# Two q products on VectorE, three first updates scaled by ScalarE, and low parts held behind the gathers' issue

**Profiler page.** One profiled execution on the slowest core, in us unless ns is written; L12 is line 12 of the kernel. 1 busy time (PEld: TensorE's weight loads), 2 busy tenths in 40 slices (PEclk: granted clock), 3 DMA queues, 4 the chain that ended last, 5 costly groups with the idle time before them and its releaser, 6 DMA issues.

```text
span 837.5 us, 16455 instructions
## 1 busy us (share of the span) xinstructions
PE 812.2 (97%) x6005; PEld 776.8 (93%) x6005; DVE 507.9 (61%) x1143; ACT 299.9 (36%) x607; POOL 243.6 (29%) x276
## 2 busy tenths in 40 slices
PE   9999994899999999999999999999999999999996
PEld 5888883699999999999999999999999999999996
DVE  9999997847554755475546554655466556642432
ACT  2566652432343234322432333233323332333221
POOL 4322211588713041304130414050405040504001
PEclk9999996899999999999999999999999999999999
DMA  8898853402300230023002300230023002300000
GB/s 297 282 317 297 293 167 103 158 1 76 104 28 1 75 104 19 9 75 103 19 9 75 103 19 9 75 103 19 9 75 103 19 9 74 93 21 19 1 1 32
DMA packets 25921, 71.18 MB, mean 85 GB/s; under 512 B 3824, under 2 KB 10480, under 8 KB 25888
## 3 DMA queue, kind: packets, MB, share of 16 engines
q1 hardware_dynamic: 19296, 56.41, 20.7%
q0 software_dynamic: 3136, 9.64, 3.6%
q10 hardware_dynamic: 3456, 4.72, 1.5%
HBM read 61.32 MB, written 9.44 MB: 84 GB/s over the span
## 4 chain that ended last, share of the span: by engine, by line
PE 80%; DVE 2%; issue 1%; DMA 0%; POOL 0%; POOLq 0%; ACT 0%; DVEq 0%; ACTq 0%
PE ps_up L1998 48%; PE ps_acc L1998 30%; PE ps_turn_again L1199 1%; PE ps_turn L2004 1%; DMA x_tok<-x_rows,slot_token 0%; PE ps_turn_again L988 0%; PE ps_turn_again L1225 0%; PE ps_up L2004 0%; DVE quick_at_row L1051 0%; DVE quick_at_row L901 0%; POOL out L1792 0%; POOL x_tok L1829 0%; POOLq L590 0%; DVE x_low L1982 0%; DVE h_low L1931 0%
## 5 line engine op out<-in xcount | busy, mean ns | idle before, releaser
L1998 PE MATMUL ps_up<-z_high,gated_high 128*128 128x384 f32 x576 | 195.6, 340 | 0.0
L1769 POOL TENSOR_TENSOR w_low<-w_raw,w_high 128x384 fp32r<-128x384 f32 x124 | 122.5, 1014 | 243.2 <-ACT w_high L1858 242.7
L1998 PE MATMUL ps_up<-z_low,gated_high 128*128 128x384 f32 x576 | 192.6, 334 | 0.0
L1998 PE MATMUL ps_up<-z_high,gated_low 128*128 128x384 f32 x576 | 192.5, 334 | 0.0
L1998 PEld LDWEIGHTS ps_up<-z_high,gated_high 128*128 128x128 f32 x576 | 108.4, 188 | 0.0
L1998 PEld LDWEIGHTS ps_up<-z_low,gated_high 128*128 128x128 f32 x576 | 108.1, 188 | 0.2
L1998 PEld LDWEIGHTS ps_up<-z_high,gated_low 128*128 128x128 f32 x576 | 108.3, 188 | 0.0
L1942 DVE TENSOR_TENSOR act_out<-ps_up,act_out 128x384 f32<-128x384 f32 x96 | 53.4, 557 | 86.0 <-ACT act_out L1874 84.3
L1877 ACT CAST u_high<-ps_up 128x384 fp32r<-128x384 f32 x95 | 45.8, 482 | 166.3 <-DVE ps_up L1946 166.3
L1998 PE MATMUL ps_acc<-gated_high,u_high 128*128 128x384 f32 x285 | 95.9, 336 | 0.0
L1874 ACT ACTIVATE act_out<-ps_up 128x384 f32<-128x384 f32 x96 | 47.3, 492 | 135.6 <-PE ps_up L1998 127.8
(11 more groups left out here) (258 smaller groups left out, 1421.8 us busy)
## 6 DMA issues: line engine op xcount, KB each, us to landing
w_raw<-in_experts SPq DMA_DIRECT2D x64, 384.0 KB, 3.1
qka_in<-in_qka SPq DMA_DIRECT2D x22, 770.5 KB, 5.9
gated_raw<-in_gated SPq DMA_DIRECT2D x12, 576.0 KB, 5.8
v_in<-in_v SPq DMA_DIRECT2D x24, 192.0 KB, 5.7
x_rows<-y_rows ACTq DMA_DIRECT2D x24, 192.0 KB, 4.0
qka_in<-in_qka SPq DMA_DIRECT2D x2, 512.0 KB, 4.6
qka_in<-in_qka SPq DMA_DIRECT2D x2, 258.5 KB, 3.4
out<-o_tok,to_rows POOLq DMA_INDIRECT x24
```

Of the source, the lines that this page charges most:

```text
L1769: part = pool.tensor_tensor(w.low[:, m % RING, cols], w.raw[:, m % RING, cols], w.high[:, m % RING, cols].bitcast(F32), ALU.subtract)
L1998: mm = pe.matmul(acc, lhs[a], rhs[b], start=(first and i == 0), stop=(last and i == 2))
```

**Old kernel.**

- time, median of 3: 838.55 us (838.34 to 839.05)
- profiled execution: time, span: 839.43 us, 837.5 us
- busy, PE / DVE / ACT / POOL: 97% / 61% / 36% / 29%
- chain that ended last: PE, DVE, issue: 80%, 2%, 1%
- granted clock of PE, 0 to 129.6 us: 1.00
- granted clock of PE, 134.2 to 150 us: 0.50
- granted clock of PE, 150 to 155 us, after 155 us: 0.57, 1.00
- PE busy, 45 to 106 us: 61.00 of 61.00 us
- reverse scan of unit 2 (14.39 us) on DVE: 1.22 us
- issue of the first and second gather (149.71, 151.07 us) on POOL: 1.06, 0.96 us
- table at the end of `choose`, DVE, 158.75 to 159.90 us: 1.15 us
- third `h_low` of the third expert on DVE; first product that reads it: 333.51 us; 335.87 us

**Computes.**

```python
# attention, batch 4, heads 8, sequence 768, head_dim 48
for t in range(S):
    state = alpha[:, :, t, :, None] * state + einsum('bhd,bhe->bhde', k[:, :, t], v[:, :, t])
    y[:, :, t] = einsum('bhd,bhde->bhe', q[:, :, t], state)
# experts: N 3072 tokens, D 384, E 8, F 1024; (token, expert) pairs in order of falling logit
logits = x @ w_gate
for idx in argsort(-logits.flatten()):
    ...   # the token goes to the expert if it is still free and the expert has room (N // E)
out[mask_e] = maximum(x[mask_e] @ w1[e], 0) @ w2[e]
# gated layer, d_ff 1536
g = x @ w_gate2
out = (g * sigmoid(g) * (x @ w_val)) @ w_out
```

**Patch.** VectorE makes the q products of units 0 and 1, and GpSimd starts at unit 2. The states of units 0 to 2 are no longer set to zero and added to; ScalarE scales the update out of PSUM straight into the state. Warming products are cut in the head (22 to 18, 10 to 4) and ahead of the turned tiles (6, 4, 3 to 6, 2, 1). The last product with the gate goes ahead of the first counts. VectorE waits, before its two first low parts, for a memset that stands behind the three gathers' issue on GpSimd, and it makes them between the x parts. Four operations at the end of `choose` move to step `s == 1` of the next phase.

```diff
--- before.py
+++ after.py
@@ -28,9 +28,9 @@
 PAIRS = H // 2
 HALF = 64
 DECAY_UNIT = 2.0 ** 40
-WARMUPS = 22
-FILL = (8, 10)
-WARM_TURNS = (6, 4, 3)
+WARMUPS = 18
+FILL = (8, 4)
+WARM_TURNS = (6, 2, 1)
 SEG = P + 1
 ALPHA_AT = 2 * PAIRS * P
 QKA = ALPHA_AT + PAIRS * SEG + 1
@@ -179,9 +179,8 @@
             dve.wait_ge(zeroed, 1)
             dve.memset(decay_starts[:, :, 0:1], DECAY_UNIT).then_inc(zeroed, 1)
             dve.memset(undecay_starts[:], 0.0).then_inc(zeroed, 1)
-            for b in range(B):
-                dve.memset(state[b][:], 0.0).then_inc(zeroed, 1)
-            dve.wait_ge(zeroed, B + 3)
+            dve.memset(state[B - 1][:], 0.0).then_inc(zeroed, 1)
+            dve.wait_ge(zeroed, 4)
 
             def decays(u):
 
@@ -205,6 +204,11 @@
                     dve.wait_ge(undecay_ready, u)
                 dve.reciprocal(undecay_starts[:, :, 0], decay[b][:, ::-1, P]).then_inc(ends_ready, 1)
 
+            def first_scale_q(u):
+
+                dve.wait_ge(*((qk0_in, 16), (qka_loaded[1], 16))[u])
+                dve.tensor_tensor(q_dec[u][:], part(u, 0), decay[u][:, :, 1:SEG], ALU.mult).then_inc(q_ready, 1)
+
             def undecays(u):
 
                 if u >= 2:
@@ -262,13 +266,14 @@
             for u in range(2):
                 decays(u)
                 undecays(u)
+                first_scale_q(u)
             for u in range(UNITS):
                 if u + 2 < UNITS:
                     decays(u + 2)
                 if u == 0:
                     dve.wait_ge(mask_in, 16)
                 mask_scores(u // B, u % B)
-                if 1 <= u <= UNITS - B:
+                if B <= u <= UNITS - B:
                     advance((u - 1) // B, (u - 1) % B)
                 if u + 2 < UNITS:
                     undecays(u + 2)
@@ -300,15 +305,11 @@
 
                     pool.wait_ge(y_cols_ready, u - 3)
                 pool.wait_ge(decay_ready, u + 1)
-                if u == 0:
-                    pool.wait_ge(qk0_in, 16)
-                if u == 1:
-                    pool.wait_ge(qka_loaded[1], 16)
                 pool.tensor_tensor(q_dec[u % B][:], part(u, 0), decay[u % B][:, :, 1:SEG], ALU.mult).then_inc(q_ready, 1)
 
             pool.memset(zeros[:].bitcast(F32), 0.0).then_inc(wide_zeroed, 1)
             quick.set_up(pool)
-            for u in range(UNITS):
+            for u in range(2, UNITS):
                 scale_q(u)
                 if u == B - 1:
                     quick.set_up_tables(pool)
@@ -359,9 +360,22 @@
                     scaled = act.mul(state[b][:, a, :], state[b][:, a, :], ends[j % 2][:, a:a + 1])
                 scaled.then_inc(state_ready, 1)
 
+            def first_state(j):
+
+                act.wait_ge(ends_scaled, j + 1)
+                act.wait_ge(update_ready, j + 1)
+                for a in range(PAIRS):
+                    scaled = act.mul(state[j][:, a, :], ps_state[:, a * D:(a + 1) * D], ends[j % 2][:, a:a + 1])
+                scaled.then_inc(state_added, 1)
+                act.wait_ge(state_added, j + 1)
+                act.sem_inc(state_ready, 1)
+
             def step(i, j, first=False, ahead=True, split_after={1: 0, 3: 1}, scaled=True, to_scale=True):
                 if scaled and not first:
-                    state_scale(i, j - 1)
+                    if isinstance(i, int) and i == 0:
+                        first_state(j - 1)
+                    else:
+                        state_scale(i, j - 1)
                 y_cols_copy(i, j)
                 if not first:
                     y_copy(i, j - 1)
@@ -519,11 +533,11 @@
                     quick.spread_ends(pe)
                 step(CH - 1, j, ahead=(j < 2), keys=False, updated=False, ends=(j == B - 2))
             half = CH * B // 2
-            quick.count_first(pe, 1, [t for t in range(half) if t % CH < CH - 1])
             pe.wait_ge(y_cols_copied, UNITS)
 
             pe.wait_ge(k_tok_ready, UNITS - B + 2)
             gate_and_turn(CH - 1, B - 1, last_turned_out)
+            quick.count_first(pe, 1, [t for t in range(half) if t % CH < CH - 1])
             quick.count_first(pe, 2, [t for t in range(half, TILES) if t % CH < CH - 1])
             quick.count_first(pe, 3, range(CH - 1, TILES - 1, CH))
             quick.count_first(pe, 4, [TILES - 1])
@@ -1098,6 +1112,7 @@
                                    self.expert_numbers.unsqueeze(1).broadcast_to(te), ALU.mult))
             link(dve.tensor_reduce(self.number, self.numbered, AX_X, ALU.add))
         if s == 1:
+            self.lay_phase_cuts(dve)
             for of, into in ((o.best, self.slot_best), (self.number, self.slot_number)):
                 link(dve.tensor_tensor(self.held_part, self.held, of.unsqueeze(1).broadcast_to(by_slot), ALU.mult))
                 link(dve.tensor_reduce(into, self.held_part, AX_X, ALU.add))
@@ -1178,9 +1193,13 @@
         link(dve.tensor_reduce(best, self.limited[:], AX_X, ALU.max))
         link(dve.tensor_tensor(best, best, self.free_cap[:], ALU.min))
         link(dve.tensor_tensor(self.choice[:], self.limited[:], best.unsqueeze(2).broadcast_to(te), ALU.is_equal))
+
+    def lay_phase_cuts(self, dve):
+
+        link = lambda ins: self.link(dve, ins)
+        fine = [P, FINE_ROUNDS, FINE_CUTS - 1]
         link(dve.tensor_tensor(self.width[:], self.base[:], self.low_apart, ALU.subtract))
         link(dve.tensor_scalar(self.fine_step, self.fine_scale[:], self.width[:, 0:1], None, ALU.mult))
-        fine = [P, FINE_ROUNDS, FINE_CUTS - 1]
         link(dve.tensor_tensor(self.fine_cuts[:], self.numbers[:, 1:FINE_CUTS].unsqueeze(1).broadcast_to(fine),
                                self.fine_step.unsqueeze(2).broadcast_to(fine), ALU.mult))
         link(dve.tensor_copy(self.base[:], self.low_apart))
@@ -1687,6 +1706,7 @@
         o_copied = sem("o_copied")
         last_o_copied = sem("last_o_copied")
         gathers_begun = sem("gathers_begun")
+        first_gathers_begun = sem("first_gathers_begun")
         loads_begun = sem("loads_begun")
         stores_begun = sem("stores_begun")
 
@@ -1829,6 +1849,7 @@
                     pool.indirect_dma_start(
                         out=x_tok[:, t, :], out_offset=None, in_=x_rows,
                         in_offset=bass.IndirectOffsetOnAxis(ap=slot_token[:, t:t + 1], axis=0)).then_inc(first_rows[t], 16)
+                pool.memset(quick.row_zero[:], 0).then_inc(first_gathers_begun, 1)
                 pool.sem_inc(rows_known, 1)
                 for m in range(FIRST_LOWS, RING):
                     pool.wait_ge(w_low_ready, m)
@@ -1972,9 +1993,9 @@
                 quick.first_list_vector(dve)
                 quick.first_settle_vector(dve)
                 quick.keep_apart(dve)
-                for m in range(FIRST_LOWS):
-                    first_low(m)
+                dve.wait_ge(first_gathers_begun, 1)
                 for t in range(T3 - 1):
+                    first_low(t)
                     dve.wait_ge(first_high_ready, t + 1)
                     dve.tensor_tensor(by_tile(x_low, t), by_k(ps_acc[t]), by_tile(x_high, t).bitcast(F32), ALU.subtract)
                 for k in range(K1):
```

**Outcome.** New time over old: 0.9971, so close to no change.

The changed kernel takes 836.22 us (median of 11 runs, 835.97 to 836.52), the kernel before 838.65 us beside it (11 runs, 838.34 to 839.05): 2.43 us less, ratio 0.9971, interval 0.9963 to 0.9978. The prediction was 837.2 us with a range of 836.2 to 838.4, so the time lies inside the range by 0.02 us, at its very edge.

A forecast was written before the change was run, and what follows sets the result against it. VectorE was taken to pace the head, with the gap behind attention limited separately by the third gather and first h_low. Savings of 0.8 + 0.35 + 0.2 = 1.35 us gave 837.2 us, range 836.2 to 838.4.

The forecast's parts named there:

- three terms: Savings forecast: 0.8 us in the head, 0.35 us around the third gather, 0.2 us at the first h_low.
- in the head VectorE sets the pace: Head: TensorE last waits for unit 4's masked scores, at 32.92 us; what that wait loses goes through to attention's end.
- removing three state updates: Head: three state updates of 0.35 us leave VectorE; overlapping their neighbours, they give 0.25 each, 0.75 us together.
- the two q products on VectorE: Head: 1.38 us added and 1.67 removed, but the first product waits for data too, so only 0.1 us is counted.
- ScalarE finishes each scaling just before the next update wants the PSUM bank: Head: ScalarE, waiting much of this time, has each scaling done just before the next update needs the bank.
- cutting warming products matters nothing: Head: the removed warm-up products leave holes that VectorE bounds anyway; no saving of their own.
- the third gather's issue falls from 1.64 to 1.0 us: Gap: with low parts held back, rows land 0.6 us earlier; low parts between x parts give 0.25 back: 0.35 us.
- moving the phase's table: Gap: the table out of the way of the first h_low removes TensorE's 0.18 us wait, counted as 0.2 us.
- the table ahead of the third h_low: Experts: the table comes back ahead of the third h_low, which has 1.8 us of slack and needs 1.15.
- the moved gate product: Last gate product moved ahead of the counts: saves nothing, since VectorE's comparisons bound there.
- the strongest way to slower: First transposes: four fewer warming products, clock rises some 4 us later, 839.3 us; slower by over 0.2% given 0.08.

**Why the prediction came out at the edge of its range.**

The main cause of the result: the kernel took 2.43 us less because two waits in series were shortened, VectorE's queue in the first 32 us of attention (with the head's change alone 1.28 us less) and the path from the third gather to the first expert's products (with that half alone 1.18 us less). What follows runs on a saturated TensorE (busy for 668.00 of the 668.00 us from 157 to 825) and so keeps the gain. The prediction had these mechanisms and their signs; it forecast 1.35 us, of which three terms were too small by about 0.3 us each. All three missed in the same direction. That the time still fell into the range, by 0.02 us, is luck.

- Said: in the head VectorE sets the pace, and what the masked scores of unit 4 gain goes through. Held. TensorE starts on them at 31.76 us instead of 32.92, and the attention is over 1.16 us earlier.
- Said: removing three state updates of 0.35 us gives 0.25 each, 0.75 us. Held, by the trace: from the masked scores of unit 1 to those of unit 4 VectorE needs 13.24 us instead of 13.98. It was not tested alone.
- Said: the two q products on VectorE add 1.38 us and remove 1.67, and as the first one waits for data too, they give 0.1 us. This step failed in size, the largest miss in the head. The products add 0.60 us each to the queue, since neighbours overlap, and not 0.69; the two operations that GpSimd's products held lose 0.79 and 0.87 us; and the first product did not wait for data, as it starts 0.61 us behind the key product before it. By the trace the third decay scan starts at 11.44 instead of 11.85 us, 0.41 us earlier; with the q products put back on GpSimd the kernel lost 0.46 us. There GpSimd's product started at 5.01 us and the reverse scan at 5.18, and the scan took 2.10 us instead of 1.23; in the kernel before both started at 4.96, and GpSimd's product took 2.20 instead of 1.18. The Trainium skill, in "SBUF — State Buffer", section "SBUF: two separate sides", calls the port pair that the two engines share an exclusive lock: of a VectorE instruction with two SBUF inputs and a GpSimd instruction that reads SBUF the one that starts first holds it for its whole length. The trace agrees about in size: the scan was lengthened by 0.87 us where 1.00 us of the product was still to come, and in the other order the product by 1.02 us beside a scan of 1.23.
- Said: ScalarE finishes each scaling just before the next update wants the PSUM bank, and cutting warming products matters nothing as VectorE bounds anyway. The first half held in the changed kernel: the scalings are done at 23.81 and 28.14 us, the updates start at 23.89 and 28.34. The second is in doubt. With the warming products put back the kernel took 836.65 us, 0.49 more by the medians, but four of its nine runs were as fast as the changed kernel's. In the traced one, of the longer five, TensorE reached the outputs of unit 4 at 32.42 us although the scores had been masked by 31.80, and most of that delay was two updates that waited for ScalarE's scaling. So the limit that was read from the kernel before had moved: with VectorE faster, TensorE and ScalarE come right behind it. Why some runs lose nothing is open.
- Said: the third gather's issue falls from 1.64 to 1.0 us and its rows land 0.6 us earlier, of which the low parts between the x parts give 0.25 back. The first held (0.96 us, and the turn of its tile comes 0.67 us sooner after the issue). The giving back was too large: by the start of the first down product 0.06 us of the 0.67 are gone, so this term was 0.61 us and not 0.35. With the low parts made early again the issue was at 1.65 us and the kernel lost 0.44 us.
- Said: moving the phase's table removes TensorE's 0.18 us wait for the first h_low (the low part of the expert's hidden values, which VectorE makes). Wait and place held, the size did not: with the table put back the kernel lost 0.56 us. The idle time in the bracket is counted from the recorded end of the product before, and that record, 0.34 us long, reaches well over the start of the next one when nothing waits, 0.17 us on. The starts of the products around the wait show 0.45 us with the table put back and 0.46 in the kernel before.
- Said: in the experts the table ahead of the third h_low fits the slack, and the moved gate product saves nothing. Both held. TensorE is busy without a gap from 157 to 825 us in the changed kernel's trace. The kernel with the head's change alone has the gate product behind the counts, as before, and its third gather starts 118.69 us behind the outputs of unit 4, exactly as in the changed kernel.
- Said, as the strongest way to slower: with four fewer warming products before the first transposes TensorE's clock rises 4 us late. Neither the premise nor the delay came about. The change leaves the six products ahead of the first tile in place and cuts those behind the first and the second. The granted clock rose near 151.9 us, 2.3 us ahead of the first expert's first product, where it had been 2.5. The margin is thinner than that: in three kernels with the same warming products there (the q products back on GpSimd, the table put back, the head's warming put back) it rose only 0.6 to 0.9 us ahead of that product, and from the third gather's issue to the first down product they needed 7.22 to 7.29 us instead of 7.06. That the late rise costs these 0.2 us is not shown, but it goes with them.

The traces account for the whole within what executions differ by. From the outputs of unit 4 to the fourth product that reads an h_low, where TensorE is saturated, the changed kernel needs 1.14 us less than the kernel with the head's change alone. Ahead of them it is 1.16 us faster than the profiled execution of before; against the kernel with only the half behind attention changed, whose head has the code of before and reaches these outputs at 33.21 us, it is 1.39 (with 0.06 taken off for data that landed later). That makes 2.30 to 2.53 us, and the medians say 2.43. Scaling the three first updates on ScalarE and the fewer warming products between the tiles were not tested alone. The profiled execution of before was 0.8 us slower than its median, with VectorE waiting 0.75 us longer for one round of counts; reading the two spans against each other would have given 3.3 us and one cause too many.

**What to carry to other kernels.**

Price a product moved between two engines that hold each other up by the queue's start times with and without it, not by its own duration: here 0.60 us came in and 0.8 to 0.9 us went out per product. When the limiting engine gets faster, read the slack of the next ones again: in the kernel before TensorE waited 0.44 us with its filling work in place, and with VectorE faster the same filling made the traced head 0.66 us longer, though four of nine runs lost nothing. And where an engine's recorded operations overlap, price a wait by the starts on both sides of it, since the idle time shown was 0.18 us and its removal gave 0.5.
